# One run of mixing matmuls per tile instead of four, in a fused attention and two-layer kernel

### What is the reference?

```python
scores = scale * q @ k.T + bias                 # 2 x 8 heads, 768 x 768, head width 64
scores = where(is_global | is_local, scores, -1e9)   # first 8 keys, or the last 96
a = exp(scores - max) / (sum + 1e-9)
x = (a @ v) as (1536 tokens, 512)
h = x @ w_in                                    # 512 -> 1024
solu = h * softmax(h)
y = layernorm(solu) * g_ln @ w_out              # 1024 -> 512
n = y / rms(y) * rms_g
out = (silu(n @ w_gate) * (n @ w_val)) @ w_out2 # 512 -> 1536 -> 512
```

### What does the change do?

At the end of each of the first three steps of a turn nothing is mixed any more; at the end of the fourth step all four pairs of the tile are mixed one after the other. In the turn before the first tile the mixing stays in each step. The turned probabilities get four buffers in place of two, one for each pair, and the copy into one waits for the mixing four pairs back instead of two. The rows of gains, which are used once at the start, lie in a buffer that is loaded later, in place of one of their own.

```diff
-        gain_rows = sbuf(whole, "gain_rows", [K1 + KM, P])
...
-            probs_t = sbuf(one, "probs_t", [HALF, 2, 2, 2, P])
+            probs_t = sbuf(one, "probs_t", [HALF, pairs, 2, 2, P])
...
             w0_raw = sbuf(one, "w0_raw", [P, 2, KM, FF])
+            gain_rows = w0_raw[0:K1 + KM, 0, 0, 0:P]
...
-                if n >= 2:
-                    act.wait_ge(mixed_ready, n - 1)
-                nc.scalar.activation(probs_t[:, p % 2], turned[0:HALF, :], ACT.Copy).then_inc(probs_t_ready, 1)
+                if n >= pairs:
+                    act.wait_ge(mixed_ready, n - pairs + 1)
+                nc.scalar.activation(probs_t[:, p], turned[0:HALF, :], ACT.Copy).then_inc(probs_t_ready, 1)
...
-                                        v_in[:, even, half, head * d:(head + 1) * d], probs_t[:, p % 2, h, half],
+                                        v_in[:, even, half, head * d:(head + 1) * d], probs_t[:, p, h, half],
                                         start=(half == 0), stop=(half == 1))
                 ins.then_inc(mixed_ready, 1)
+
+            def mix_tile(a, even):
+                for p in range(pairs):
+                    mix_pair(a, even, p)
...
-                    mix_pair(a, 1 - even, p)
+                    if p == 3:
+                        mix_tile(a, 1 - even)
```

More of the change, by code:

```diff
@@ L937, in _ @@
                 act.dma_start(bounds_i[:, i, :], n.bitcast(I32).partition_broadcast(P)).then_inc(bounds_in, 16)
-            act.dma_start(gain_rows[0:K1], g_ln.rearrange("(k p) -> k p", p=P)).then_inc(gains_loaded, 16)
-            act.dma_start(gain_rows[K1:], rms_g.rearrange("(k p) -> k p", p=P)).then_inc(gains_loaded, 16)
+            act.dma_start(gain_rows[0:K1, :], g_ln.rearrange("(k p) -> k p", p=P)).then_inc(gains_loaded, 16)
+            act.dma_start(gain_rows[K1:, :], rms_g.rearrange("(k p) -> k p", p=P)).then_inc(gains_loaded, 16)
             round_qk(0, 0)
@@ L1786, in _ @@
             pe.wait_ge(gains_loaded, 32)
-            pe.transpose(turned_x[:, 0:K1 + KM], gain_rows[:], ident[0:K1 + KM, 0:K1 + KM]).then_inc(gains_turned, 1)
+            pe.transpose(turned_x[:, 0:K1 + KM], gain_rows, ident[0:K1 + KM, 0:K1 + KM]).then_inc(gains_turned, 1)
             score_pair(0, 0)
```

### What does the profiler show before the change?

The page is one execution under the profiler, slowest core; times in us unless marked ns, Lnnn a source line. Parts: engine busy times, 40 slices in busy tenths (PEclk is TensorE's granted clock), DMA queues, the critical chain, the costliest instruction groups (busy, mean ns, idle before and its releaser), DMA issues.

```text
span 566.3 us, 10310 instructions
## 1 busy us (share of the span) xinstructions
PE 535.0 (94%) x3481; PEld 458.9 (81%) x3481; DVE 441.1 (78%) x947; ACT 295.6 (52%) x649; POOL 126.3 (22%) x264
## 2 busy tenths in 40 slices
PE   1786999999999999999899999999999999999997
PEld 1654777777777777777799999999999999999996
DVE  5768879788878987967888856877878787786666
ACT  3667667768787778775866523422432331241221
POOL 4530331153233052335521330021003003000000
PEclk9997899999999999999999999999999999999999
DMA  8666333555542453101020021021020002100013
GB/s 216 191 173 188 112 99 91 145 172 148 152 127 71 118 168 106 65 1 38 1 91 23 1 74 39 1 76 38 0 75 15 22 0 74 37 0 2 19 57 148
DMA packets 23715, 44.93 MB, mean 79 GB/s; under 512 B 2812, under 2 KB 8968, under 8 KB 23672
## 3 DMA queue, kind: packets, MB, share of 16 engines
q1 hardware_dynamic: 23360, 44.38, 26.5%
q10 hardware_dynamic: 312, 0.01, 0.0%
HBM read 39.13 MB, written 5.24 MB: 78 GB/s over the span
## 4 chain that ended last, share of the span: by engine, by line
PE 73%; DVE 14%; ACT 4%; issue 4%; POOL 3%; DMA 1%; ACTq 0%; DVEq 0%; SPq 0%
PE hidden L463 9%; PE hidden L464 8%; PE hidden L465 8%; PE scores_b L465 3%; PE scores_a L465 3%; PE scores_a L464 3%; PE scores_b L464 3%; PE scores_a L463 3%; PE scores_b L463 3%; PE turned L463 3%; PE turned L464 3%; PE turned L465 3%; PE mixed L1583 3%; PE turned L1568 3%; PE y_acc L465 2%
## 5 line engine op out<-in xcount | busy, mean ns | idle before, releaser
L854 ACT ACTIVATE acts<-gate 128x512 fp32r<-128x512 f32 x36 | 22.8, 633 | 118.1 <-DVE gate L1353 111.1
L464 PE MATMUL hidden<-down_lo,acts 128*128 128x512 f32 x144 | 56.6, 393 | 0.0
L465 PE MATMUL hidden<-down_hi,acts 128*128 128x512 f32 x144 | 56.5, 392 | 0.0
L463 PE MATMUL hidden<-down_hi,acts 128*128 128x512 f32 x144 | 56.3, 391 | 0.0
L1370 DVE TENSOR_TENSOR out_acc<-hidden,out_acc 128x512 f32<-128x512 f32 x60 | 41.4, 690 | 12.2 <-PE hidden L465 10.5
L732 ACT ACTIVATE probs<-logits,neg_max 128x232 f32<-128x232 f32 x96 | 45.7, 481 | 6.0 <-DVE neg_max L1167 6.0
L742 ACT ACTIVATE probs_t<-turned 116x512 f32<-116x512 f32 x48 | 28.6, 596 | 38.2 <-PE turned L1568 37.9
L463 PE MATMUL hidden<-in_hi,xt_hi 128*128 128x512 f32 x96 | 42.4, 442 | 1.6 <-POOL in_lo L689 1.1
L463 PE MATMUL scores_a<-yt_hi,w_hi 128*128 128x256 f32 x144 | 40.9, 284 | 0.0
L463 PE MATMUL turned<-yt_hi,w_hi 128*128 128x256 f32 x144 | 40.8, 284 | 0.0
L463 PE MATMUL scores_b<-yt_hi,w_hi 128*128 128x256 f32 x144 | 40.8, 283 | 0.0
(11 more groups left out here) (181 smaller groups left out, 1640.5 us busy)
## 6 DMA issues: line engine op xcount, KB each, us to landing
qk_raw<-qk_pairs SPq DMA_DIRECT2D x96, 180.0 KB, 3.2
v_in<-v_windows SPq DMA_DIRECT2D x12, 448.0 KB
w_raw<-w_gate SPq DMA_DIRECT2D x6, 512.0 KB, 3.6
w_raw<-w_val SPq DMA_DIRECT2D x6, 512.0 KB, 4.7
down_raw<-w_down SPq DMA_DIRECT2D x6, 512.0 KB, 3.7
out<-out_acc SPq DMA_DIRECT2D x12, 256.0 KB, 2.0
staging<-w_in SPq DMA_DIRECT2D x2, 1024.0 KB, 7.4
staging<-w_out SPq DMA_DIRECT2D x2, 1024.0 KB, 6.6
```

The source lines that it names most:

```text
L463: pe.matmul(acc, hi, other_hi, start=first, stop=False)
L464: pe.matmul(acc, hi, other_lo, start=False, stop=False)
L465: return pe.matmul(acc, lo, other_hi, start=False, stop=last)
L854: nc.scalar.activation(act_hi[:, half].rearrange("p f n -> p (f n)"), gate[:, half], ACT.Copy).then_inc(act_rounded, 1)
```

### How long did it take before?

| what | value |
| --- | --- |
| time, median of 3 runs | 569.49 us (569.06 to 569.85) |
| span of the profiled execution (its own time is not recorded apart) | 566.3 us |
| PE busy | 535.0 us, 94% |
| DVE busy | 441.1 us, 78% |
| ACT busy | 295.6 us, 52% |
| chain that ended last, by engine | PE 73%, DVE 14%, ACT 4%, issue 4%, POOL 3% |

### What was predicted before the run?

TensorE's order was taken to pace the second and third step, VectorE's chain the turn's end. Of 8 to 11 us saved, about 0.6 us a turn, 7 us, was counted, giving 562.5 us (556 to 570).

### Faster or slower?

Slower: a run takes 0.73% more time than it did.

The changed kernel takes 573.11 us (median of 4 runs, 572.83 to 573.32), the kernel before 569.27 us (median of 4 runs, 568.34 to 569.85). The ratio is 1.0073, with a 95% interval of 1.0060 to 1.0086: slower by 3.8 us, or 0.7%.

What follows compares the result with a forecast made beforehand.

Steps and rivals of the forecast that it cites:

- What the change saves on TensorE: First stage, mixing blocks: three of four matmul-kind changes a tile go, 0.75 to 1.05 us a tile, 8 to 11 us.
- What the longer block costs: End of the fourth step: block grows by 1.3 us, nearly using up 1.6 us of slack before VectorE's scaling; small waits.
- ScalarE's copy of these cannot get later: Copy of the turned probabilities: it waits for an older mixing, so the change cannot delay it; no cost counted.
- What the removal brings: Second and third step of a turn: their mixing blocks are chain links; about 0.6 us a turn, 7 us won.
- The way to the other side: Longer block delays scaling and scores more than earlier steps win: one us a turn less half the gain, 575 us; slower 0.18.

### Why was the prediction wrong?

The prediction was 562.5 us (556 to 570), faster; measured were 573.1 us against 569.3 us. The main cause of the measured outcome: the long block of mixing stands at the end of the fourth step, behind TensorE's wait for the reciprocals and ahead of what the other two engines take next, the mixed heads that VectorE scales and the turned probabilities that ScalarE copies. With all four pairs mixed there and the first three also where they were before, the kernel took 579.5 us instead of 569.0 us: 10.5 us for the longer block. With the mixing of the first three pairs moved a few instructions ahead, into the wait for the reciprocals, it took 569.0 us instead of the changed kernel's 573.1 us, and that wait fell from 8.7 to 0.9 us. Four buffers and the new addresses alone gave 569.03 us, so they have no part in it.

- **What the change saves on TensorE: right.** The prediction said that joining four blocks saves 0.75 to 1.05 us of TensorE's time a tile, 8 to 11 us in all, since each change from one kind of matmul to another costs some 0.3 us. TensorE's busy time fell by 10.6 us. Some of that is its clock, which stood at the 1.2 GHz level for 10.2 us before and for 3.4 us in the changed kernel; over eight turns at the 2.4 GHz level in both it fell by 0.9 us a turn, inside the range.
- **What the longer block costs: this is the step that failed.** The prediction saw that the block at the end grows by 1.3 us, set it against 1.6 us of room ahead of VectorE's scaling in one tile, and charged only small waits for it. The length was right (1.31 us a turn, 14.4 us in eleven turns). But 10.5 us of that reached the end with the short blocks kept, as said, and 7.5 us with the short blocks gone (565.6 us with the first three pairs mixed nowhere, 573.1 us with them in the long block). The room was too small in seven tiles (VectorE waited 4.3 us for the mixing, before not at all), and VectorE's scaling was not the only one behind the block. The next scores and the turned probabilities came later too. The prediction held that ScalarE's copy of these cannot get later, since it waits for an older mixing; it got later all the same, for it waits for the turning as well (3.51 us in the last turn, before 2.17 us).
- **What the removal brings: too high against the kernel before.** The prediction took the blocks of the second and third step as links of the chain and counted 0.6 us a turn, 7 us, as won. With the first three pairs' mixing left out altogether, 19.4 us less busy time, the kernel took 565.6 us: 3.5 us for 264 records. TensorE waited for VectorE's split of the next operands, its reciprocals, and ScalarE's scaling of y instead. Before, from 66 to 230 us, VectorE was busy for 139.0 of 164 us and ScalarE for 122.9; the prediction left that out of its sum. With the longer block there already, leaving out the short ones brought 6.4 us (579.5 to 573.1 us), close to the 7 us; so it is the price of the block, more than the gain, that turned the sum round.
- **The way to the other side: it is what happened, though not in each turn.** The prediction named the delay of the scaling and of the scores, with TensorE waiting for VectorE as before, and gave it 575 us; measured 573.1 us. That the figure is so near is in part luck: it rests on one us lost in each of eleven turns, but in the two quiet turns, those without the work that prepares y for the last layer, the shorter steps win the delay back (19.23 us a turn, before 19.29 us). It also missed that ScalarE is a second engine that TensorE then waits for. The loss is in the turns with more of ScalarE's and VectorE's work (22.62 us in one, before 21.97 us) and behind the last long block: with the last turn put back as before the kernel took 572.0 us, with the last two 571.3 us. Both returned less than was expected of them, because the turn that follows a long block without shorter steps of its own keeps the delay.

The Trainium skill, in "Perfetto Trace Analysis", section "Identifying the Most-Contended Engine", says that TensorE's matmul busy share is not a good measure of how close a kernel is to roofline. No run here measures that distance; what they show is that the share does not tell what TensorE's work is worth either: it was at 94% before, and 19.4 us less of busy time were worth 3.5 us.

What stays open: no run took work from VectorE or from ScalarE alone, so which of the two sets the pace in which step is read from the waits, not shown by an experiment. The move into the wait changed two things at once, it filled the wait and shortened the block at the end; the trace shows the wait filled, and no run separates the two.

### What carries over to other kernels?

When work on one engine is joined and moved, price the removal and the addition apart: time saved where other engines follow closely comes back in part as waiting (here 3.5 of 19.4 us arrived), time added just ahead of what they take next is paid for the most part (here 10.5 of 14.4 us). Look for the place where the engine waits already, and put the joined work there: here moving three of the four pairs into such a wait was worth 4.1 us against the whole block some matmuls later. A busy share of 94% does not say that the engine's work is worth its length; ask how long it would wait for the next engine if it were done sooner.

### What did the runs show of the hardware?

One more record of mixing in a row costs little: 24 records more lengthen the block from 0.59 to 1.90 us, 54.6 ns each at a granted clock of 1.00 (the 2.4 GHz level), though each has its own weights. The Trainium skill, in "TensorE: Matmul & The Clock Gate", section "Wait — 56ns, not 53.3ns?", gives 55.6 ns from start to start for 128 columns at the higher clock; the trace comes within 2% of it, with 54.6 ns.

A block of eight costs 0.59 - 8 x 0.0546 = 0.15 us more than its eight records at that pace, and the matmuls beside it some 0.2 us more (six matmuls of 512 columns take 1.57 us ahead of a block and 1.48 us without one, four of the scores 0.55 and 0.44 us behind one and without). So a change to this kind of matmul and back costs about 0.35 us here.

TensorE's clock can move a comparison by a good part of a microsecond. Two profiled runs had the changed kernel's instructions up to 210 us, but 6.8 us at the 1.2 GHz level where the changed kernel had 3.4 us: the one with the last turn put back got to the scores there 0.6 us later than the changed kernel (210.88 us against 210.28 us), the one with the last two turns put back 0.5 us later (210.79 us).
